# Gate buffers moved behind the other buffers of the dense and expert stages; expert weight loads wait longer; the first expert's weights split by GpSimd

**Profile.** How to read it: one execution, slowest core, us unless ns; L and a number is a source line. 1 busy time by engine, 2 the same in 40 slices (tenths; PEclk the granted TensorE clock), 3 DMA queues, 4 the chain that set the end, 5 groups by cost and what they waited for, 6 DMA issues and landing times.

```text
span 2565.0 us, 39836 instructions
## 1 busy us (share of the span) xinstructions
PE 2487.6 (97%) x15288; PEld 2070.5 (81%) x15288; DVE 1297.4 (51%) x2426; ACT 875.6 (34%) x1900; POOL 430.6 (17%) x350
## 2 busy tenths in 40 slices
PE   6999989989999999999999999999999999999999
PEld 5888888878888868788878887887887887888887
DVE  5766557678777765443333333333333333333344
ACT  5867557756666641111111111111111111111111
POOL 7665547300000011100000000000000000000000
PEclk9989779989999999999999999999999999999999
DMA  1110101020000010110101101101101011011013
GB/s 60 43 43 22 43 23 37 2 86 13 0 0 0 25 32 1 43 41 17 42 14 41 41 13 47 41 13 42 41 17 42 9 49 39 13 45 41 17 25 70
DMA packets 58883, 79.31 MB, mean 31 GB/s; under 512 B 37584, under 2 KB 38352, under 8 KB 56656
## 3 DMA queue, kind: packets, MB, share of 16 engines
q1 hardware_dynamic: 54256, 63.33, 8.1%
q10 hardware_dynamic: 4464, 13.50, 1.6%
HBM read 71.81 MB, written 5.01 MB: 30 GB/s over the span
## 4 chain that ended last, share of the span: by engine, by line
PE 76%; issue 2%; DVE 1%; ACT 0%; DMA 0%; POOL 0%; DVEq 0%; ACTq 0%; POOLq 0%
PE ex_h L52 38%; PE ex_y L52 37%; DVE de_hg L770 0%; DVE de_en L757 0%; DVE de_g_lo L750 0%; DMA de_stage<-w_in 0%; ACT de_g_hi L703 0%; DVE de_en L755 0%; DVE de_w_lo L739 0%; POOL ex_w_lo L1001 0%; DVE ex_term L1116 0%; DVE ex_acc L1130 0%; PE ex_logits L52 0%; POOL ex_col L1017 0%; ACT de_en L709 0%
## 5 line engine op out<-in xcount | busy, mean ns | idle before, releaser
L1162 DVE SCALAR_TENSOR_TENSOR ex_r_lo<-ex_h,ex_r_hi 128x512 fp32r<-128x512 f32 x384 | 264.5, 690 | 963.6 <-ACT ex_r_hi L1050 963.6
L1050 ACT ACTIVATE ex_r_hi<-ex_h 128x512 fp32r<-128x512 f32 x384 | 229.5, 598 | 1334.1 <-PE ex_h L52 1334.1
L52 PE MATMUL ex_h<-x_lo,ex_w_hi 128*128 128x512 f32 x1152 | 456.8, 397 | 12.3 <-issue 12.3
L52 PE MATMUL ex_h<-x_hi,ex_w_hi 128*128 128x512 f32 x1152 | 456.6, 396 | 0.0
L52 PE MATMUL ex_h<-x_hi,ex_w_lo 128*128 128x512 f32 x1152 | 456.1, 396 | 0.0
L52 PE MATMUL ex_y<-ex_r_hi,ex_w_hi 128*128 128x512 f32 x1152 | 451.3, 392 | 1.2 <-DVE ex_r_lo L1162 1.2
L52 PE MATMUL ex_y<-ex_r_lo,ex_w_hi 128*128 128x512 f32 x1152 | 449.0, 390 | 0.0
L52 PE MATMUL ex_y<-ex_r_hi,ex_w_lo 128*128 128x512 f32 x1152 | 448.8, 390 | 0.0
L1001 POOL TENSOR_TENSOR ex_w_lo<-ex_stage,ex_w_hi 128x512 fp32r<-128x512 f32 x96 | 124.4, 1295 | 1748.8 <-ACT ex_w_hi L1032 1714.0
L52 PEld LDWEIGHTS ex_h<-x_hi,ex_w_lo 128*128 128x128 f32 x1152 | 216.8, 188 | 65.9 <-issue 13.3
L52 PEld LDWEIGHTS ex_h<-x_hi,ex_w_hi 128*128 128x128 f32 x1152 | 216.5, 188 | 50.6 <-issue 0.5
(11 more groups left out here) (135 smaller groups left out, 3346.9 us busy)
## 6 DMA issues: line engine op xcount, KB each, us to landing
ex_stage<-w_exp SPq DMA_DIRECT2D x16, 1536.0 KB, 6.3
ex_pb<-p_rows SPq DMA_DIRECT2D x90, 256.0 KB, 3.3
at_qT<-q_t ACTq DMA_DIRECT2D x10, 512.0 KB, 4.6
at_v_in<-v ACTq DMA_DIRECT2D x11, 384.0 KB, 3.2
at_k_in<-k ACTq DMA_DIRECT2D x10, 384.0 KB, 4.9
out<-ex_stage SPq DMA_DIRECT2D x60, 64.0 KB, 2.0
de_stage<-w_in SPq DMA_DIRECT2D x8, 384.0 KB, 3.3
de_stage<-w_out SPq DMA_DIRECT2D x8, 384.0 KB, 3.2
```

The source lines that it names most:

```text
L52: return nc.tensor.matmul(out, lhsT, rhs, start=start, stop=stop)
L1050: nc.scalar.activation(r[0][:, j, :], h_bank[j][:], ACT.Relu).then_inc(hi_ready, 1)
L1162: nc.vector.scalar_tensor_tensor(out=r[1][:, j, :], in0=h_bank[j][:], scalar=0.0, in1=r[0][:, j, :].bitcast(F32), op0=ALU.max, op1=ALU.sub ...
```

**Old kernel.**

- median of 3 runs: 2570.56 us (2567.76 to 2571.11)
- profiled execution, its own time: 2566.92 us
- its span, first to last instruction: 2565.0 us
- mean granted clock of TensorE: 0.975 of full
- busy: PE, DVE, ACT, POOL: 97%, 51%, 34%, 17%
- attention stage: to about 522 us
- dense stage: about 532 to 940 us
- gate logits: 940 to 948 us
- expert stage: from 948 us to the end

**Modification.** Three edits. The gate buffers are allocated behind `area`, so that `area` begins right at the end of `x_lo`: everything in it moves down by 288 bytes per partition relative to x, and nothing in it moves relative to the rest of it. SP waits for the second relu of a group's first step before it issues the load of the next group's weights. The first group's weights are copied to w_hi by POOL, between its subtractions, instead of by ACT; POOL waits for the load itself.

```diff
-        gate_in = s.sb("gate_in", [P, MC * E])
-        gate = s.sb("gate", [P, MC, 2, E], F32R)
         half = DF // 2 * DM * 4
         AREA = 8 * half + 8 * 2 * DM + 16 * 4 * TB + 32
         base = nc.sbuf_base
         s.sb("area", [P, AREA // 4])
+        gate_in = s.sb("gate_in", [P, MC * E])
+        gate = s.sb("gate", [P, MC, 2, E], F32R)
...
                     sp.wait_ge(wlo_ready, (2 * e + g + 1) * PIECES)
+                    sp.wait_ge(hi_ready, steps_before(e, g, 0) * FC + 2)
                     sp.dma_start(stage[:], w_exp[e + g, 1 - g]).then_inc(staged, 16)
...
             dense.pool(pool)
+            pool.wait_ge(staged0, 16)
             pool.wait_ge(*dense.w2_read(DF // 2))
             for i in range(PIECES):
+                cols = slice(i * PW, (i + 1) * PW)
+                nc.gpsimd.tensor_copy(w[0][0][:, cols], stage[:, cols]).then_inc(whi_ready, 1)
                 split(0, 0, i)
...
             def split(e, g, i):
-                if first(e) and g == 0:
-                    if i == 0:
-                        act.wait_ge(staged0, 16)
-                elif i == 0:
+                if i == 0:
                     act.wait_ge(staged, 16 * (2 * e + g))
...
-                if f >= DF - PIECES:
-                    split(0, 0, f - DF + PIECES)
```

**Estimate beforehand.** PE, busy 97%, was taken to set the time. Gains of 30.4 us from the moved buffers less 0.5 for POOL's split, 29.9, off the median 2570.56 gave 2541; range 2532 to 2556, 2533 to 2549 for the forecast case alone.

**After the run.** Run time went down by 1.1%.

| | before | after |
|---|---|---|
| median of the runs | 2569.16 us (4 runs) | 2542.24 us (4 runs, 2540.43 to 2544.40) |
| profiled execution, its own time | 2566.92 us | 2541.44 us |
| its span | 2565.0 us | 2539.3 us |

The ratio after to before is 0.9891, with a 95% interval of 0.9872 to 0.9909. The change took 27 us; 2541 was predicted.

What follows compares the result with a forecast made beforehand.

Steps and rivals of the forecast that it cites:

- edit 1: Dense and expert stages: moving the buffers brings `ex_h` to `ex_y`'s rate, 0.067 us a pair, 30.4 us gained.
- The rule behind it: PE's matmuls: weights' offset behind moving data, modulo 128 bytes, sets the rate; 32 slow, 0 and 96 quick.
- the gate rows: Gate matmuls before the change: same moving x, weights 96, 160, 224 bytes behind; starts 0.22 to 0.24 us apart.
- the reading by m: Gate matmuls: longer durations, 0.40 against 0.39 us, stand before the two loading m = 1, so the weights' address matters.
- Dense stage: Dense stage up to the gate: 86 pairs at 0.067 us, 5.8 us gained by the moved buffers; PE stays the bound.
- edit 3: End of dense stage: POOL's copies and subtractions delay DVE's loop 4.7 to 6.4 us against 4.9 before; 0.5 us lost.
- The sign that I named: Gate matmuls starting 5 to 7 us earlier than 939.86 would show POOL's split as put; 9 or more, POOL harmless.
- Experts: Expert stage: 384 pairs less 17 given back, at 0.067 us each, 24.6 us gained.
- DVE's wait in expert 0: PE's wait near 1060, while POOL leads: grows from 1.16 to 2 to 3 us, giving back 1.1 us.
- Edit 2: Expert groups: the later weight load just fits and leaves the stalls at the five jumps back; 0 us either way.
- The attention stage's row: PE's waits at the attention stage's jumps, 14.5 us in six without such a load: stalls are the jumps' own.

Runs made afterwards that it cites:

- The sweep: Separate kernel of matmuls alone on zeros, weights at varied offsets behind moving data: 226.6 to 233.9 ns between starts with 128 columns, 226.6 to 232.0 with 16.
- the gaps: Changed kernel with 32, 64, 128 or 256 bytes between x and the area: 2569.95, 2572.57, 2578.99, 2538.73 us, one execution each.
- edit 1 alone: Kernel before with only the gate buffers moved behind the area: ratio 0.9896, median 2542.36 us.

**Why the prediction was right.**

**The sum.** 29.9 us of gain were predicted; the medians stand 26.9 apart. That 2541 and 2542.24 lie so close is partly luck: the gain was put 3.0 too high, and the median that it was taken from, 2570.56, stood 1.4 above the 2569.16 of the result.

**The term that carried it, edit 1.** Predicted 0.067 us a pair, measured 4.147 to 4.080. The comparison of two kinds of one shape was the sound step: `ex_y` already had the distance that `ex_h` was to get. In the means over the expert stage `ex_h` fell from 233.4 to 226.7 ns, which is 0.060 us a run of nine; the other 0.006 came from `ex_y`, whose first matmul behind a run of `ex_h` had taken 232.5. The Trainium skill (SBUF — State Buffer, "A bandwidth-pool intuition that's wrong (but worth ruling out)") gives PE a second, independent read port for its weight loads; read as in the prediction, it would allow no effect of place. The sweep shows one of 3%, and the measurement decides.

**The rule behind it was wrong.** From the gate matmuls I had concluded that remainders modulo 128 of 0 and 96 are quick and 32 slow. The sweep and the gaps contradict it: 128 is slow in both, and the quick distances in the kernel are 0 and 256. Had the change put the area at 128 bytes, I would have forecast the same gain, and the kernel would have been no faster than before (2578.99 us, one execution).

Nor could the gate rows carry the reading by m. In most of the sweep's rows with 16 columns, where all eighteen matmuls load the same weights, starts follow each other at about 234, 234 and 226 ns, over and over: one long and one short duration need no change of address. And these are the third matmul of a block of six, x_hi against m = 1, in after and in the kernel with half of POOL's split moved, whose gate buffers stand at the same place:

```profile
940.75 0.39 PE L52 MATMUL ex_h<-x_hi,ex_gate 128*16 128x512 f32 x1
```

```profile
935.56 0.40 PE L52 MATMUL ex_h<-x_hi,ex_gate 128*16 128x512 f32 x1
```

The next starts 227 ns later in the one and 232 in the other. What the address does shows in the sum: the 36 gate matmuls took 8.26 us before and 8.33 after, 229.4 and 231.4 ns each, though my rule calls two of their three new distances (128 and 256) quick. That the rule and the comparison with `ex_y` pointed the same way was luck; the comparison alone was sound.

**Dense stage.** Predicted 5.8 gained by edit 1 and 0.5 lost by edit 3, 5.3; measured 4.6. With edit 1 alone it was 5.7 (408.2 to 402.5); on top of it edit 3 lost 1.1. I had the delay at 4.7 to 6.4 us over about four slices. It was 5.62 + 7.23 + 4.88 - 3 x 4.08 = 5.5 us in three. What was mis-sized is the form with ACT's copies, which I had at 4.9: in the trace of edit 1 alone five slices take 23.81 us (906.04 to 929.85) instead of 20.40, and the last L770 is 0.97 longer, 4.4 in all. The copy on POOL takes 0.61 us where DVE leaves it alone, as here in the kernel with half of the split behind the dense stage:

```profile
932.12 0.61 POOL L1013 CAST ex_w_hi<-ex_stage 128x512 fp32r<-128x512 f32 x1
```

Beside DVE it took 1.07 five times out of six, 1.0 in the mean where I had taken 0.8, and the twelve instructions filled 14.4 us where I had 12.5. The sign that I named, gate matmuls 5 to 7 us earlier, came out at 2.4 by the clock of the execution and at 4.6 measured from the first dense matmul: the sign should have been given from the stage's own start. POOL's and DVE's exclusion agrees with the Trainium skill (SBUF — State Buffer, "Who interferes with whom"): 1.65 against 0.68 us.

**Experts.** Predicted 24.6, measured 23.4. The rate is worth 384 x 0.067 = 25.7. Given back at DVE's wait in expert 0: 0.55 (1.71 against 1.16), where I had 1.1 and wrote that the wait would grow to 2 to 3; the other kernels with both kinds quick had 1.2 to 2.2. One more fall of the clock after a jump took about 1.6 (eight matmuls at 0.2 more), and the waits at the jumps were 0.4 shorter. These make 24.0; 0.6 is open.

**Edit 2.** Predicted 0, measured 0: ratio 1.0002, and written-out code shows that the stalls are the jumps' own. The attention stage's row pointed the right way, but it was no full witness: its six stalls belong to three jumps, and the dense stage's three jumps, which I hadn't looked at, have none.

**What to carry to other kernels.**

Compare matmuls of one shape with different operands by the distance of their starts; a few ns between them, times thousands, is time that no busy share shows. Then place weights and moving data at one distance modulo 512 bytes (with 128-column weights 0 was quick wherever it was tried; with 16 columns it was slow), with the odd-sized small buffers behind the large ones, and read the rate again after every new allocation. Look also at what a hardware loop's jump costs the busiest engine; writing the loop over the experts out was worth about 19 us here, two thirds of the whole change.

**What the runs showed of the hardware that I had not expected.**

- The rate of a 512-column fp32r matmul with its own 128-column weights load is between 226.7 and 233.9 ns, by the distance of the two operands in their partition; a gap of 128 bytes is bad and 256 good in the kernel.
- It also depends on the matmul before: with gaps of 64 and 128 bytes the first five `ex_y` behind a run of `ex_h` took 230.7 and 231.5 ns in the mean, the rest 226.7.
- Weights of 16 columns were slow (231.2 to 232.0) at ten of eleven offsets, quick (226.6) at 224 alone.
- A jump back over the 864 matmuls of the expert loop stalls PE for 1.8 to 2.8 us, and one over the 288 of the dense loop not at all. The granted clock then falls to its lower level in some cases and not in others with the same stall.
- DVE and POOL each wait for the other: back to back with DVE's work POOL's copies took 1.07 us instead of 0.61, and DVE's L755, which has one input in SBUF, 0.83 instead of 0.43.
